# Decay sums moved to another PSUM bank, exponentials to the end of ScalarE's slot, and the first key half's copy to VectorE

### What does this kernel compute?

```python
mag = np.sqrt(a_re * a_re + a_im * a_im)
scale = np.minimum(mag, 0.999) / (mag + 1e-06)
a_re_n, a_im_n = (a_re * scale, a_im * scale)
...
for t in range(S):
    ar, ai = (a_re_n[:, :, t, :, None], a_im_n[:, :, t, :, None])
    new_re = ar * S_re - ai * S_im
    new_im = ar * S_im + ai * S_re
    kv = np.einsum('bhd,bhe->bhde', k[:, :, t], v[:, :, t])
    S_re, S_im = (new_re + kv, new_im)
    y[:, :, t] = np.einsum('bhd,bhde->bhe', q[:, :, t], S_re)
...
h = x @ w_in          # dense pair: (h * cos(h)) @ w_out
...
h = np.maximum(x[mask] @ w1[e], 0.0)      # experts
out[mask] = gate_w[mask, None] * eom[mask, e, None] * (h @ w2[e])
```

### What was edited?

The decay sums of tile n+2 now go to the bank of the first key half, right behind the phase and ahead of the scores, and wait for that half to have been copied. The exponentials of tile n+2 are at the end of ScalarE's slot n, behind the rounding, and in a turning slot behind the sines and the table load. TensorE starts slot n only when the exponentials of tile n+1 have been read out. VectorE copies the first key half in each slot.

```diff
@@ ScalarE: decays(n), step(n)
-            nc.scalar.activation(eq[:, n % 2, :], bank[0][:, 0:M], ACT.Exp, scale=0.5)
-            nc.scalar.activation(ek[:, n % 2, :], bank[0][:, 0:M], ACT.Exp, scale=-0.5).then_inc(exps, 1)
+            sums = bank[0 if n < 2 else KEYS[0]][:, 0:M]
+            nc.scalar.activation(eq[:, n % 2, :], sums, ACT.Exp, scale=0.5)
+            nc.scalar.activation(ek[:, n % 2, :], sums, ACT.Exp, scale=-0.5).then_inc(exps, 1)
...
-            if n + 1 < NT:
-                decays(n + 1)
+            if n == 0:
+                decays(1)
             turning = at_tile == 1 and j + 1 < NG
-            if not turning:
-                copy_k(n, 0)
             copy_k(n, 1)
             copy_q(n, 0)
...
             if turning:
                 sines(G * (j + 1), G)
                 act.preload_act_table_set("natural_log_exp_and_others")
+            if n + 2 < NT:
+                decays(n + 2)
             if logging:
                 reciprocal_guess(j + 3)
@@ VectorE: step(n)
-            if at_tile == 1 and j + 1 < NG:
-                copy_k(n, 0)
+            copy_k(n, 0)
@@ TensorE: phase(n, dst), front_sums(n), the loop over tiles
             starts = n % C == 0
+            if n >= AHEAD:
+                pe.wait_ge(wrapped, n)
...
             pe.wait_ge(log_ready, n // G + 1)
-            wait(pe, exps, n)
-            if n >= 2:
-                pe.wait_ge(wrapped, min(n + AHEAD - 1, NT))
-            mm(bank[0][:, 0:M], upto[:, :], tile(logd, n), start=True, stop=True).then_inc(front, 1)
+            if n < 2:
+                wait(pe, exps, n)
+                dst = bank[0]
+            else:
+                pe.wait_ge(kT_copied[0], n - 1)
+                dst = bank[KEYS[0]]
+            mm(dst[:, 0:M], upto[:, :], tile(logd, n), start=True, stop=True).then_inc(front, 1)
...
         for n in range(NT):
+            if n >= 1:
+                pe.wait_ge(exps, min(n + 2, NT))
             turn_keys(n, 0)
...
             if n + AHEAD < NT:
-                pe.wait_ge(exps, n + 2)
+                wait(pe, exps, 2)
                 phase(n + AHEAD, bank[0][:, 0:M])
+            if n + 2 < NT:
+                front_sums(n + 2)
             score(n, 0)
             score(n, 1)
-            if n + 2 < NT:
-                front_sums(n + 2)
         output(NT - 1)
```

### What does the profiler show before the change?

The page is one execution under the profiler, slowest core; times in us unless marked ns, Lnnn a source line. Parts: engine busy times, 40 slices in busy tenths (PEclk is TensorE's granted clock), DMA queues, the critical chain, the costliest instruction groups (busy, mean ns, idle before and its releaser), DMA issues.

```text
span 1057.4 us, 22693 instructions
## 1 busy us (share of the span) xinstructions
PE 949.2 (90%) x7487; PEld 877.0 (83%) x7488; DVE 551.2 (52%) x952; ACT 570.9 (54%) x1054; POOL 257.4 (24%) x273
## 2 busy tenths in 40 slices
PE   0568888899799999999999999974799999999996
PEld 0357777788699999999999999974599999999995
DVE  4478888877675546564655565537122222322221
ACT  5677888776776666666666666640122222222221
POOL 0000000000054626262626262510122212221111
PEclk9889999999999999999999999985899999999998
DMA  9427766346366747473747374737787768770110
GB/s 172 66 49 113 115 114 108 54 83 184 117 200 219 238 138 244 133 254 121 246 132 247 130 245 134 251 109 237 248 264 246 245 193 261 250 245 30 39 39 2
DMA packets 209982, 172.26 MB, mean 163 GB/s; under 512 B 152583, under 2 KB 157762, under 8 KB 209536
## 3 DMA queue, kind: packets, MB, share of 16 engines
q1 hardware_dynamic: 202832, 160.01, 53.8%
q0 software_dynamic: 3968, 10.82, 3.2%
q10 hardware_dynamic: 3120, 0.59, 0.4%
HBM read 111.58 MB, written 61.18 MB: 163 GB/s over the span
## 4 chain that ended last, share of the span: by engine, by line
PE 76%; ACT 6%; DVE 5%; issue 5%; DMA 5%; SPq 1%; DVEq 0%; ACTq 0%; POOL 0%; POOLq 0%
PE bank L1586 19%; PE bank L1597 19%; PE bank L1726 12%; PE bank L1696 12%; DMA wexp<-expert_parts 3%; PE bank L1704 2%; PE bank L1550 2%; PE bank L1616 1%; PE bank L1490 1%; PE bank L1507 1%; PE bank L1497 1%; PE bank L1530 1%; PE bank L1672 1%; PE bank L1609 1%; DVE ai L1175 1%
## 5 line engine op out<-in xcount | busy, mean ns | idle before, releaser
L1404 DVE SCALAR_TENSOR_TENSOR rr<-bank,rr 128x384 f32<-128x384 f32 x128 | 71.4, 558 | 136.1 <-ACT rr L928 135.9
L1586 PE MATMUL bank<-x_hi,win_lo 128*128 (+1 forms) x384 | 132.9, 346 | 4.4 <-DVE range L1390 4.4
L995 ACT CAST hT_hi<-bank 128x512 fp32r<-128x512 f32 x62 | 33.3, 589 | 184.4 <-PE bank L1704 184.4
L661 POOL TENSOR_TENSOR ew_lo<-ew_raw,ew_hi 128x512 fp32r<-128x512 f32 x96 | 127.2, 1324 | 14.6 <-issue 6.8
L1597 PE MATMUL bank<-wout_hi,g_lo 128*128 128x384 f32 x384 | 128.8, 335 | 2.1 <-DVE g_lo L1409 2.1
L1586 PE MATMUL bank<-x_hi,win_hi 128*128 (+1 forms) x384 | 130.0, 339 | 0.0
L1586 PE MATMUL bank<-x_lo,win_hi 128*128 (+1 forms) x384 | 129.9, 338 | 0.0
L1597 PE MATMUL bank<-wout_hi,g_hi 128*128 128x384 f32 x384 | 128.7, 335 | 0.0
L1597 PE MATMUL bank<-wout_lo,g_hi 128*128 128x384 f32 x384 | 128.3, 334 | 0.0
L1726 PE MATMUL bank<-wexp,hT_hi 128*128 x496 | 126.6, 336 | 0.0
L659 POOL CAST ew_hi<-ew_raw 128x512 fp32r<-128x512 f32 x96 | 63.6, 663 | 251.8 <-DMA ew_raw<-in_moe_w 251.3
(11 more groups left out here) (193 smaller groups left out, 1941.0 us busy)
## 6 DMA issues: line engine op xcount, KB each, us to landing
wexp<-expert_parts SPq DMA_DIRECT2D x96, 512.0 KB, 4.7
ew_raw<-in_moe_w SPq DMA_DIRECT2D x96, 256.0 KB, 3.0
expert_parts<-ew_hi SPq DMA_DIRECT2D x96, 256.0 KB, 2.1
expert_parts<-ew_lo SPq DMA_DIRECT2D x96, 256.0 KB, 2.5
ar<-in_a_re SPq DMA_DIRECT2D x24, 192.0 KB, 4.6
qs<-in_q SPq DMA_DIRECT2D x24, 192.0 KB, 3.1
ks<-in_k SPq DMA_DIRECT2D x24, 192.0 KB, 4.0
vs<-in_v SPq DMA_DIRECT2D x24, 192.0 KB, 3.1
```

What stands on the lines that cost most here:

```text
L661: nc.gpsimd.tensor_tensor(ew_lo[:, i % PB, :], ew_raw[:, i % PB, :], ew_hi.bitcast(F32)[:, i % PB, :], ALU.subtract).then_inc(piece_split, 1)
L1404: nc.vector.scalar_tensor_tensor(out=r, in0=bank[f % HB][:, 0:GT], scalar=TURN, in1=r, op0=ALU.mult, op1=ALU.mult).then_inc(g_full, 1)
L1586: last = mm(bank[f % HB][:, 0:GT], w[:, kk, f * P:(f + 1) * P], x[:, bass.ds(g * G, G), kk, :], start=(m == 0), stop=(m == len(parts) - 1))
```

### How long did it take before?

| quantity | value |
|---|---|
| median of three runs | 1061.16 us (1055.16 to 1062.39) |
| the profiled execution | 1059.47 us, span 1057.4 us |
| PE busy | 949.2 us, 90% of the span |
| VectorE busy | 551.2 us, 52% |
| ScalarE busy | 570.9 us, 54% |
| GpSimd busy | 257.4 us, 24% |

### What was expected?

No single engine bounds the scan slots; the loop through bank 0 (wrap, decay sums, exponentials) does. Minus 13, plus 12 of new waiting, plus 12 less 9 for copies: about 2 us slower, 1063 us, 8 in 10 between 1050 and 1075.

### Faster or slower?

Slower: a run takes 1.3% more time than it did.

The changed kernel took 1072.6 us (median of four runs, 1069.54 to 1077.2) against 1060.62 us for the kernel before (the three runs of the page before and a fourth): a ratio of 1.0129, with a 95% interval from 1.0081 to 1.0177. It is slower by about 12 us. The profiled execution took 1074.72 us with a span of 1072.9 us.

What follows compares the result with a forecast made beforehand.

Steps and rivals of the forecast that it cites:

- The new wait: Slots after turning slots: TensorE's key transposes wait for ScalarE's exponentials, 1.7 us in each of seven, about 12 us.
- The way out that it named: Turning slots: ScalarE, relieved of 10 us, seldom delays TensorE; VectorE's idle time takes copies; 1049 us; over 1% faster 0.14.
- The gain: Scan slots, 60 to 240 us: TensorE's waits for VectorE's wrap before the decay sums go, up to 13.3 us.
- VectorE's copies: First key half in 17 more slots: 0.68 us each, 12 us, less 9 us of VectorE's waits for exponentials.
- one within 1%: Whole kernel: a time within 1% of the kernel before, chance 0.62.

### Why was the prediction right on the way the time went and short on the size?

**What slowed the kernel.** The change puts the decay sums into the PSUM bank of the first key half, so TensorE can't transpose the next tile's keys before ScalarE has read the sums out with its exponentials; in a turning slot those exponentials stand behind sines and a table load. That tie is the main cause. With this wait alone added to the kernel before, in the seven slots that follow a turning one, the time went from 1059.6 to 1074.98 us. With the tie alone avoided in the changed kernel, by transposing the key half into another bank in the same seven slots, it went from 1072.6 to 1061.48 us, and the eight middle slots, each from the start of one tile's key transposes to the next, went from 85.2 to 66.4 us in sum (67.3 before the change). The sums take columns 0 to 383 of the bank and the keys 0 to 511, so the data alone ask for the wait. The Trainium skill, "PSUM — Partial Sum Buffer", section "PSUM bank collisions raise a hardware error", says that PSUM has to be guarded by bank and quadrant and not by address, so by that rule other columns of the same bank would not have spared it; no run here tries that.

**The new wait: right mechanism, too small.** The prediction counted 1.7 us in each of seven turning slots, 12 us, from the lag that one slot of the kernel before showed. With the wait alone added to that kernel, five of the seven grew by 1.74 to 1.76 us, the first by 1.94 and the last by 3.10, 13.7 us in all. In the changed kernel they grew by 17.9 us, 2.6 each. Two of them again grew by 1.78, from 8.96 to 10.74 us, the first by 2.2 and the last by 3.1. In three others (8.94 or 8.96 before, 11.97 to 11.99 after) the same ScalarE chain also waited for VectorE and TensorE. The changed kernel's timeline of ScalarE in one of these shows it:

```profile
96.78 0.58 ACT L785 COPY kT<-bank 96x512 f32<-96x512 f32 x1 [1.17 <-PE bank L1502]
...
98.03 0.53 ACT L753 ACTIVATE cs_even<-ai 128x384 f32<-128x384 f32 x1 [0.18 <-DVE ai L1176]
...
101.87 0.58 ACT L779 COPY qT<-bank 96x512 f32<-96x512 f32 x1 [0.84 <-PE bank L1512]
...
107.11 0.48 ACT L774 ACTIVATE ek<-bank 128x384 f32<-128x384 f32 x1
```

Here 1.17 us pass until the first transposes of the slot are there, as in the slots of 10.74 us too, then 0.18 us for VectorE's wrap and 0.84 us for the queries, before the chain comes to the exponential that lets TensorE go on. With 10.74 us as the slot without the last two, 10.74 + 0.18 + 0.84 = 11.76 us come near the 11.98 us of this slot. Once the exponential sets TensorE's next start, the waits on ScalarE's way to it count. The prediction read the delay off a schedule in which nothing hung on that exponential. The way out that it named, that ScalarE, relieved of copies, reaches its exponentials early enough, did not come about: TensorE waited 16.6 us for them between 60 and 240 us.

**The gain: the waits went, and a lower clock took part of it.** The prediction took all 13 us of TensorE's waits for the wrap off the time. Those waits did go. In the kernel before 5.8 us of them stood in first slots of groups, 1.1 in middle ones and 6.4 in third ones; the first slots became 7.4 us shorter, but the third ones stayed at 63.4 us in sum. Where TensorE's granted clock was 1.00 before and after, most of the gain came: three first slots lost 3.2 us of such waits and 2.1 us of their time, and one third slot lost 1.67 us of them and went from 10.09 to 8.22 us. Three other third slots fell to the lower clock behind the new pause and took 9.15 us each, against 8.45, 8.46 and 7.50 before. What a fall costs there is seen in the changed kernel with ScalarE copying the first key half as before: two third slots of this kind, of 8.45 us each in the kernel before, came after pauses of 2.09 and 2.08 us, and only the second fell (columns as in the windows of the page before):

```profile
105.09:112.63 7.54, 7.54 (x102) 6.36 (x103) 5.19 (x9) 6.14 (x11) 0.00 (x0) 1.00 0.78 146
160.76:169.90 9.14, 9.14 (x102) 7.58 (x103) 5.19 (x9) 6.33 (x11) 0.00 (x0) 0.81 0.98 157
```

In the changed kernel the second of them is

```profile
165.42:174.57 9.15, 9.15 (x103) 7.63 (x104) 5.89 (x10) 5.75 (x10) 0.00 (x0) 0.81 0.97 154
```

TensorE is busy throughout in all three, and the fall costs 9.14 - 7.54 = 1.6 us, about 4.8 us in three slots. The last third slot grew by 1.9 us more, with a pause of 2.48 us for which the trace names no cause. The clock worked the other way in first slots: three of them had shown the lower clock before the change, and of the 7.4 us up to 4.6 us are the clock's, an estimate from their lengths and granted clocks. Over the stage the granted clock was 0.97 before and 0.95 after in the mean of 60 to 260 us, so an estimate of what it took of the 12 us is 0.02 x 200 = 4 us; the prediction put it at nothing. The kernel with the tie avoided and ScalarE copying as before, which keeps the early sums and the place of the exponentials, came to 1054.08 us, 1059.63 - 1054.08 = 5.55 us below the kernel before. That is what this part of the change was worth, less the waits that the other bank brought in; its clock was 1.00 in the same stretch of the profiled execution, and how much of the 5.55 us is the clock's stays open.

**VectorE's copies: near what was said.** The prediction had 12 us of copies less 9 us of waits that they could fill, 3 us. Alone on the kernel before they cost 4.2 us (1063.79 against 1059.6 us). With the tie avoided they cost 7.4 us (1061.48 against 1054.08 us), and with the tie in place about 2 us (1072.6 against 1070.58 us), which the spread of these runs doesn't separate from nothing. That the tie covers the copies is likely by these figures, but the spread leaves it unproven. One piece of their cost lies outside the slots that were counted. The changed kernel's timeline of VectorE in the last slot:

```profile
274.84 3.42 DVE L1245 SCALAR_TENSOR_TENSOR win_lo<-win_raw,win_hi 128x1536 fp32r<-128x1536 f32 x2
278.17 0.68 DVE L1204 COPY kT<-bank 96x512 f32<-96x512 f32 x1
```

The copy stands behind 3.42 us of weight splitting for the dense pair, and the scores waited 1.35 us for it; the stretch from the last slot's start to the first matmul of the dense pair grew from 13.3 to 15.4 us. With ScalarE copying again in the changed kernel it was 13.3 us.

**The sum.** It was -13 + 12 + 12 - 9, about 2 us slower, and 1063 us. The slots gave -7.4 + 17.9 + 0, that is 10.5 us, and the last slot 2.1 more, 12.6 us. The time of 1072.6 us lies within the stated 1050 to 1075 us, near its upper end; the change that was thought likeliest, one within 1%, was not the one measured, and slower by over 1% had been given 0.24. The sign of so small a remainder of large terms was luck, and the width of the range did the rest. The step that failed is the sizing of the two large terms, both in the same direction: a gain of 13 us that took no account of the lower clock behind the new pauses and came to 7.4 us, and a new wait of 12 us, read from a schedule that didn't yet depend on it, that came to 17.9 us.

### What carries over to other kernels?

When an operand moves to a buffer that another engine's next step reuses, the release of that buffer becomes a start condition for the next round: list what stands ahead of the releasing instruction in its engine's order, and count every wait on that way, not only the lag seen in the old trace. A wait that is removed is not yet time gained: here 12.2 us of waits went from first and third slots and 7.4 us of their time, in part because pauses elsewhere brought TensorE's lower clock into slots that had run at 1.00. And a part can show a different price beside a longer wait and without it (2 and 7.4 us for the copies here, if with a wide spread), so test parts both on the kernel before and on the kernel after.

### What did the hardware show beyond that?

TensorE's granted clock fell after some of the new pauses and not after others. Windows of the changed kernel around the ends of two turning slots (columns as in the windows of the page before: busy us of each engine, then the clock, the DMA share and GB/s):

```profile
106.00:108.00 2.00, 0.35 (x3) 0.35 (x4) 2.00 (x4) 1.58 (x3) 0.00 (x0) 0.96 0.00 0
108.00:110.00 2.00, 2.00 (x11) 1.82 (x9) 1.36 (x4) 0.50 (x1) 0.00 (x0) 0.50 0.44 86
110.00:112.00 2.00, 2.00 (x50) 1.68 (x52) 1.87 (x3) 1.73 (x3) 0.00 (x0) 0.69 1.15 209
112.00:114.00 2.00, 2.00 (x33) 1.45 (x24) 0.46 (x1) 0.74 (x3) 0.00 (x0) 1.00 0.72 133
134.00:136.00 2.00, 0.02 (x1) 0.00 (x0) 1.97 (x4) 1.97 (x4) 0.00 (x0) 1.00 0.00 0
136.00:138.00 2.00, 1.73 (x32) 1.55 (x34) 2.00 (x5) 0.83 (x3) 0.00 (x0) 1.00 0.11 24
```

TensorE had stood for 2.09 us before it began at 107.65 us, and for 2.25 us before it began at 136.27 us. After the first pause the clock was at its lower level (0.50 of full speed, 1.2 of 2.4 GHz) through 108 to 110 us and 0.69 in the mean of the next 2 us; after the second, hardly longer one it stayed at 1.00. With ScalarE copying the first key half as before in the changed kernel, a pause of 2.09 us left the clock at 1.00, too, and another of 2.08 us was followed by a fall; so the length of the last pause alone doesn't tell, and what else decides it is open. An estimate from the rows for a fall: 2 x 0.50 + 2 x 0.31 = 1.6 us of full speed lost, the same as the 1.6 us by which the two third slots of that run differ. The Trainium skill, "TensorE: Matmul & The Clock Gate", section "What's actually happening", says that the throttled state is the default and that activity releases it; the first pause agrees with that, 0.50 after it and 1.00 again from 112 us. The prediction priced the pauses alone and nothing for the clock behind them.
